# Other routing groups and a finer first expert in a fused attention and mixture-of-experts kernel

**Profiler page.** How to read it: one execution, slowest core, us unless ns; L and a number is a source line. 1 busy time by engine, 2 the same in 40 slices (tenths; PEclk the granted TensorE clock), 3 DMA queues, 4 the chain that set the end, 5 groups by cost and what they waited for, 6 DMA issues and landing times.

```text
span 367.6 us, 9486 instructions
## 1 busy us (share of the span) xinstructions
PE 340.2 (93%) x3863; PEld 292.0 (79%) x3863; DVE 230.6 (63%) x518; ACT 159.9 (43%) x349; POOL 116.2 (32%) x139
## 2 busy tenths in 40 slices
PE   5899999999999998788999999999999999899970
PEld 5688888888888786648999999999999998654350
DVE  6686678677877877846575757575767571414170
ACT  1255455445544663215555555555555551111160
POOL 2786454578847944620001010101010101200000
PEclk9999999999999999789999999999999999999995
DMA  7799998999655611149999595454527469999458
GB/s 132 143 218 289 240 282 212 226 220 252 139 110 118 146 33 37 58 120 324 395 341 316 199 317 207 140 204 147 203 96 244 132 204 356 395 393 390 171 207 308
DMA packets 109644, 79.61 MB, mean 217 GB/s; under 512 B 78894, under 2 KB 102719, under 8 KB 109600
## 3 DMA queue, kind: packets, MB, share of 16 engines
q1 hardware_dynamic: 103744, 72.62, 65.6%
q10 hardware_dynamic: 3808, 3.67, 3.5%
q0 software_dynamic: 2048, 2.70, 2.1%
HBM read 68.15 MB, written 13.51 MB: 222 GB/s over the span
## 4 chain that ended last, share of the span: by engine, by line
PE 76%; DMA 8%; DVE 7%; issue 4%; POOL 2%; ACT 0%; SPq 0%; DVEq 0%; POOLq 0%; ACTq 0%
PE bank L1601 18%; PE bank L1642 18%; PE bank L1405 7%; PE bank L1433 6%; DMA home<-in_moe_w_dram 5%; PE bank L1440 3%; PE bank L1426 3%; PE bank L1335 3%; PE bank L1345 2%; PE bank L1367 2%; PE bank L1326 2%; DVE am L1061 2%; PE bank L1356 2%; PE bank L1540 2%; DVE home L1300 2%
## 5 line engine op out<-in xcount | busy, mean ns | idle before, releaser
L676 POOL DMA_INDIRECT slot_logits<-Lg,idu x16 | 15.3, 956 | 145.4 <-DVE Lg L1189 143.0
L1601 PE MATMUL bank<-xgTp_low,w1p_high 128*128 128x224 f32 x192 | 53.8, 280 | 1.6 <-issue 1.6
L1642 PE MATMUL bank<-hTp_high,w2p_low 128*128 128x224 f32 x192 | 53.3, 278 | 0.0
L1642 PE MATMUL bank<-hTp_low,w2p_high 128*128 128x224 f32 x192 | 52.7, 274 | 0.0
L1601 PE MATMUL bank<-xgTp_high,w1p_low 128*128 128x224 f32 x192 | 52.7, 274 | 0.0
L1601 PE MATMUL bank<-xgTp_high,w1p_high 128*128 128x224 f32 x192 | 52.6, 274 | 0.0
L1642 PE MATMUL bank<-hTp_high,w2p_high 128*128 128x224 f32 x192 | 52.5, 273 | 0.0
L1168 DVE TENSOR_TENSOR w2p_low<-w2s,w2p_high 128x1536 fp32r<-128x1536 f32 x16 | 28.1, 1754 | 32.2 <-ACT w2p_high L737 32.2
L1061 DVE TENSOR_TENSOR am<-bank,upper 128x512 f32<-128x512 f32 x48 | 30.9, 686 | 22.9 <-PE bank L1405 22.8
L1601 PEld LDWEIGHTS bank<-xgTp_low,w1p_high 128*128 128x128 f32 x192 | 36.8, 192 | 1.8 <-issue 1.8
L1642 PEld LDWEIGHTS bank<-hTp_high,w2p_low 128*128 128x128 f32 x192 | 36.9, 192 | 0.6 <-issue 0.6
(11 more groups left out here) (226 smaller groups left out, 697.9 us busy)
## 6 DMA issues: line engine op xcount, KB each, us to landing
w1s<-in_moe_w_dram SPq DMA_DIRECT2D x8, 1536.0 KB, 6.7
w2s<-in_moe_w_dram SPq DMA_DIRECT2D x8, 1536.0 KB, 6.9
home<-in_moe_w_dram SPq DMA_DIRECT2D x5, 1536.0 KB, 15.0
rin<-in_r_dram SPq DMA_DIRECT2D x48, 96.0 KB, 3.6
kin<-in_k_dram SPq DMA_DIRECT2D x24, 192.0 KB, 4.2
vin<-in_v_dram SPq DMA_DIRECT2D x24, 192.0 KB, 3.7
out_dram<-home SPq DMA_DIRECT2D x11, 384.0 KB, 4.6
w1s<-in_moe_w_dram SPq DMA_DIRECT2D x6, 512.0 KB, 5.0
```

The costliest lines, as they stand in the source:

```text
L676: g.indirect_dma_start(out=l_d, out_offset=bass.IndirectOffsetOnAxis(ap=idu[e % 2][j][0:n, :], axis=0), in_=Lg[0:n, j, e, :], in_offset=No ...
L1601: last = T.matmul(bank[2 + f // 2][:, (f % 2) * T1:(f % 2 + 1) * T1], w1p[part_w][:, kk, f * P:(f + 1) * P], xgTp[part_x][:, kk, :], start ...
L1642: last = T.matmul(out_y, w2p[part_w][:, f, kk * P:(kk + 1) * P], hTp[part_h][:, f, :], start=(f == 0 and i == 0), stop=(f == NF - 1 and i ...
```

**Timings so far.**

| what | value |
|---|---|
| time, median of 3 runs | 372.48 us (369.34 to 372.92) |
| the profiled execution's own time | 369.42 us |
| its span | 367.6 us |
| PE busy | 340.2 us (93%) |
| DVE busy | 230.6 us (63%) |
| ACT busy | 159.9 us (43%) |
| POOL busy | 116.2 us (32%) |
| chain that ended last, by engine | PE 76%, DMA 8%, DVE 7%, issue 4%, POOL 2% |

**Reference program.**

```python
def reference(**kw):
    x = attn(r, k, v, w, u)         # (4, 8, 768, 48) -> rows x: (3072, 384)
    x = moe(x, w_skip, w_gate, w1, w2)
    return soft_moe(x, phi, s_w1, s_w2)

def attn(r, k, v, w, u):            # per batch and head, step by step
    y[t] = r[t] @ (state + (u * k[t]) outer v[t])
    state = w * state + k[t] outer v[t]

def moe(x, w_skip, w_gate, w1, w2): # 8 experts, 384 -> 1024 -> 384
    do = x @ w_skip > 0             # rows that are not chosen stay as they are
    e = argmax(x @ w_gate); g = softmax(x @ w_gate)[e]
    return x + do * g * (relu(x @ w1[e]) @ w2[e])

def soft_moe(x, phi, w1, w2):       # 8 experts with 4 slots each
    logits = x @ phi
    slots = softmax(logits, over rows).T @ x
    out = [relu(slots[e] @ w1[e]) @ w2[e] for e in experts]
    return softmax(logits, over slots) @ out
```

**Patch.** The groups become 6, 6, 6, 4 and 2 tiles instead of 6, 6, 4, 4 and 4. The third group is ranked three steps behind its end instead of four (in step 21 for tiles 12 to 17; before, in step 20 for tiles 12 to 15); its first two scatters stand in step 23 and its other four behind the loop. The fourth group's `choose` and `one_hot` move out of steps 22 and 23 to behind the loop, and the gate logits of tiles 20 and 21 from behind the loop into step 23. Counting (`count`) becomes a function of its own and stands later; the overflow flag is worked out behind the maximum of the logits. The first expert's rows are turned, and split in high and low, in three blocks of 128 columns in three banks, each with its own signal, where one signal stood for all.

```diff
     PIECES = 3
-    GROUPS = ((0, 6), (6, 12), (12, 16), (16, 20), (20, 24))
-    RANKED = 4
+    GROUPS = ((0, 6), (6, 12), (12, 18), (18, 22), (22, 24))
+    RANKED = (10, 16, 21)
+    SCATTERED = (12, 18, 23)
     STORES = ((0, 1), *((t, t + 2) for t in range(1, NT - 1, 2)), (NT - 1, NT))
...
-        p_tot = p_yT[:, 0:E]
+        p_tot = bank[0][:, 0:E]
         IN_LOOP = 3
...
             return next((q for q, (lo, hi) in enumerate(GROUPS) if hi + offset == step), None)
+
+        def ranked_at(step):
+
+            return RANKED.index(step) if step in RANKED else None
...
             return bank[6][0:(P, T1B)[j], j * P:(j + 1) * P]
+
+        def p_first(kk):
+
+            return bank[(0, 1, 6)[kk]][:, 0:T1]
...
                     for i in range((hi - lo + 1) // 2):
-                        if t == hi + 6 + i:
+                        if t == SCATTERED[q] + i:
                             pool.wait_ge(blank_st, 16 * (E * T1 // P // BLANK))
...
             for q, (lo, hi) in enumerate(GROUPS):
-                left = [x for x in range(lo, hi) if q >= IN_LOOP or hi + 6 + (x - lo) // 2 >= NT]
+                left = [x for x in range(lo, hi) if q >= IN_LOOP or SCATTERED[q] + (x - lo) // 2 >= NT]
                 if left:
...
                     copy_xT(t - 2)
+                if t == NT - 1:
+                    copy_pair(LAST - 1)
+                    copy_pair_back(LAST - 1)
                 if group_of(t, 3) is not None:
...
                     copy_pair((t - 3) // 2)
-                if group_of(t, RANKED) is not None:
-                    copy_ranks(group_of(t, RANKED))
+                if ranked_at(t) is not None:
+                    copy_ranks(ranked_at(t))
                 if t in W1_AT:
                     w1_high(0, W1_AT.index(t))
+            exp_gates(IN_LOOP)
             copy_xT(NT - 2)
             copy_xT(NT - 1)
-            copy_pair(LAST - 1)
             copy_pair(LAST)
-            copy_pair_back(LAST - 1)
             copy_pair_back(LAST)
...
             def rows_high(e):
-                act.wait_ge(xgT_mm, e + 1)
+                if e == 0:
+                    for kk in range(KD):
+                        act.wait_ge(xgT_mm, kk + 1)
+                        high(xgTp[HI][:, kk, :], p_first(kk), xg_hi)
+                    return
+                act.wait_ge(xgT_mm, KD + e)
                 high(xgTp[HI][:, 0:2, :], bank[0][:, 0:2 * T1].rearrange("p (k t) -> p k t", t=T1), xg_hi)
...
                 lo, hi = GROUPS[q]
-                n, side = hi - lo, q % 2
+                n = hi - lo
                 V.tensor_tensor(oh_r[:, 0:n, :], io("rev").unsqueeze(1).to_broadcast([P, n, E]), g_first[:, 0:n].unsqueeze(2).to_broadcast([P, n, E]),
...
                     V.tensor_copy(oh_own[:, 0:n, :], oh[:, 0:n, :])
+                link(V.tensor_scalar(ebase[:, lo:hi], g_first[:, 0:n], -float(T1), E * T1 + BIG, ALU.mult, ALU.add))
+
+            def count(q):
+                n, side = GROUPS[q][1] - GROUPS[q][0], q % 2
                 link(V.tensor_reduce(g_add, oh[:, 0:n, :].rearrange("p c e -> p e c"), AX, ALU.add))
                 V.tensor_tensor(tot[1 - side][:, :], tot[side][:, :], g_add, ALU.add).then_inc(cum_ready, 1)
-
-                link(V.tensor_scalar(ebase[:, lo:hi], g_first[:, 0:n], -float(T1), E * T1 + BIG, ALU.mult, ALU.add))
...
                     scale_r(t + 1)
-                if t == NT - 2:
-                    choose(IN_LOOP)
                 if t % NC + 1 < NC:
...
                     add_own(t - 1)
-                if t == NT - 1:
-                    one_hot(IN_LOOP)
+                if t == GROUPS[IN_LOOP - 1][1] + 3:
+                    one_hot(IN_LOOP - 1)
+                    count(IN_LOOP - 1)
                 dve.wait_ge(rku_ready, 2 * t + 2)
...
                     link(V.tensor_copy(xt[:, :, IC], io("tok")))
-                for piece, step in ((choose, 2), (one_hot, 3), (weigh, 4), (place, 5), (spill, 5), (mask, 7)):
+                for piece, step in ((choose, 2), (one_hot, 3), (count, 3), (weigh, 4), (place, 5), (spill, 5), (mask, 7)):
                     q = group_of(t, step)
-                    if q is not None and q < IN_LOOP and (q, piece) != (IN_LOOP - 1, mask):
+                    if q is not None and (q < IN_LOOP - 1 or q == IN_LOOP - 1 and piece is choose):
                         piece(q)
+                if t == GROUPS[IN_LOOP - 1][1] + 3:
+                    weigh(IN_LOOP - 1)
+                if t == GROUPS[IN_LOOP - 1][1] + 4:
+                    place(IN_LOOP - 1)
+                    spill(IN_LOOP - 1)
+            choose(IN_LOOP)
+            one_hot(IN_LOOP)
             add_own(NT - 1)
...
             place(IN_LOOP)
+            count(IN_LOOP)
             mask(IN_LOOP - 1)
...
             spill(IN_LOOP + 1)
-
-            dve.wait_ge(total_mm, 1)
-            link(V.tensor_reduce(most[:, :], p_tot, AX, ALU.max))
-            V.tensor_single_scalar(ov_flag[:, :], most[:, :], float(T1), ALU.is_gt).then_inc(flag_ready, 1)
             mask(IN_LOOP + 1)
...
             for i in range(2):
+                if i == 1:
+                    count(IN_LOOP + 1)
                 dve.wait_ge(lmT_mm, i + 1)
...
             V.tensor_scalar(ssb[:, 0:P], ident[:, :], M["0"][:, 0:1], None, ALU.mult).then_inc(m0_ready, 1)
+
+            dve.wait_ge(total_mm, 1)
+            link(V.tensor_reduce(most[:, :], p_tot, AX, ALU.max))
+            V.tensor_single_scalar(ov_flag[:, :], most[:, :], float(T1), ALU.is_gt).then_inc(flag_ready, 1)
...
             def rows_low(e):
-                dve.wait_ge(xg_hi, 2 * e + 1)
+                if e == 0:
+                    for kk in range(KD):
+                        dve.wait_ge(xg_hi, kk + 1)
+                        low(xgTp[LO][:, kk, :], p_first(kk), xgTp[HI][:, kk, :]).then_inc(xg_lo, 1)
+                    return
+                dve.wait_ge(xg_hi, KD + 2 * e - 1)
                 low(xgTp[LO][:, 0:2, :], bank[0][:, 0:2 * T1].rearrange("p (k t) -> p k t", t=T1), xgTp[HI][:, 0:2, :])
-                dve.wait_ge(xg_hi, 2 * e + 2)
+                dve.wait_ge(xg_hi, KD + 2 * e)
                 low(xgTp[LO][:, 2, :], bank[1][:, 0:T1], xgTp[HI][:, 2, :]).then_inc(xg_lo, 1)
...
                 c = t % NC
+                if t == NT - 1:
+                    x_T(t - 2)
                 pe.wait_ge(aT_ready, t + 1)
...
                             last.then_inc(A_mm, 1)
+                if ranked_at(t - 1) is not None:
+                    pe.wait_ge(rk_ready, ranked_at(t - 1) + 1)
                 if t >= 4 and t % 2 == 0:
...
                     back(t - 1)
-                if t >= 2:
+                if 2 <= t < NT - 1:
                     x_T(t - 2)
+                if t == NT - 1:
+                    pe.wait_ge(st_ready, t // NC * (NC - 1) + c)
+                    gate_pair(LAST - 1)
                 pe.wait_ge(v_in[t % 3], 16 * (t // 3 + 1))
...
                     pe.wait_ge(lg_ready, 2 * ((t - 4) // 2 + 1))
-                if group_of(t - 1, RANKED) is not None:
-                    pe.wait_ge(rk_ready, group_of(t - 1, RANKED) + 1)
                 if c + 1 < NC:
...
                                     start=(m == 0), stop=(c == 0 and m == 1), tile_position=(0, h % 2 * HS))
+                if t == NT - 1:
+                    pair_T(LAST - 1)
                 if c >= 1:
...
                 last.then_inc(y_mm, 1)
-                if c + 1 < NC:
+                if c + 1 < NC and t < NT - 2:
                     pe.wait_ge(st_ready, t // NC * (NC - 1) + c + 1)
-                if group_of(t, RANKED) is not None:
-                    ranks(group_of(t, RANKED))
+                if ranked_at(t) is not None:
+                    ranks(ranked_at(t))
                 if t >= 3 and t % 2 and t < NT - 1:
                     gate_pair((t - 3) // 2)
+            back(NT - 1)
             ranks(IN_LOOP)
-            back(NT - 1)
             x_T(NT - 2)
             x_T(NT - 1)
-            gate_pair(LAST - 1)
             gate_pair(LAST)
-            pair_T(LAST - 1)
             pair_T(LAST)
...
             ranks(IN_LOOP + 1)
-            pe.wait_ge(cum_ready, len(GROUPS))
-            T.matmul(p_tot, ones[:, :], tot[len(GROUPS) % 2][:, :], start=True, stop=True).then_inc(total_mm, 1)
...
                     o = bank[0][:, kk * T1:(kk + 1) * T1] if kk < 2 else bank[1][:, 0:T1]
+                    if e == 0:
+                        o = p_first(kk)
                     for m, n in ((0, P), (1, T1B)):
                         last = T.transpose(o[:, m * P:m * P + n], xg[0:n, e, m, kk * P:(kk + 1) * P], ident[0:n, 0:n])
-                last.then_inc(xgT_mm, 1)
+                    if e == 0 or kk == KD - 1:
+                        last.then_inc(xgT_mm, 1)
...
             logit_tiles(range(4, G4)).then_inc(lmT_mm, 1)
-            warm_up(4, p_b)
+            pe.wait_ge(cum_ready, len(GROUPS))
```

(4 more changed lines are left out.)

**Effect.** The kernel now needs 0.85% less time.

| kernel | median, us | range | runs |
|---|---|---|---|
| before, beside the changed one | 370.59 | 369.34 to 372.92 | 10 |
| changed | 367.85 | 367.07 to 368.90 | 10 |

The ratio is 0.9915 with a 95% interval of 0.9891 to 0.9939, so 3.15 us of 370.6 (2.3 to 4.0). The two profiled executions took 369.42 and 367.45 us, 1.97 apart (spans 367.6 and 365.6 us). PE is busy for 339.5 us after (93%), DVE for 231.0 (63%), ACT for 159.7 (44%), POOL for 116.2 (32%); in the chain that ended last (the work traced back from the last instruction) PE has 81%, DVE 7%, DMA 6%, issue 2%.

What follows compares the result with a forecast made beforehand. The prediction took POOL's scatters to bound the hand-over, then S0 ahead of the turning, with a full PE in the experts. Gains of 0.9 and 1.2 us, given as about 2.2, took 372.48 to 370.3 us, range 367.5 to 372.6.

Steps and rivals of the forecast that it cites:

- The end is set by POOL's scatters: Hand-over from loop to experts: POOL's scatters set its end; first near 141, last about 155.2, 2.6 us sooner.
- S0's chain starts from the last group's mask: Ahead of the turning: the mask S0's chain starts from moves little, so the turning starts near 163.2, 0.9 us gained.
- the late count and the flag: In S0's chain behind the loop: counting and the overflow flag, now worked out later, add an estimated 0.4 us.
- Not all of that reaches PE: Before the turning: S0 ended at 162.87, 1.2 us before the rows came, so not all the scatters' 2.6 us reaches PE.
- The split saves 1.2 us: From the turning's start to the first product, 2.44 us before: working by thirds saves 1.2 us.
- The two terms of the prediction: Hand-over to the experts: 0.9 us from the turning's earlier start and 1.2 us from the split, given as about 2.2.
- its other side: Behind the loop: flag's read-back and late count delay the exponentials, S0 ends over 2 us later, longer ranking delays step 21; 373.5 us.

**Why the prediction fell short: the chain was read nearly right, the clock was left out.**

The prediction was 2.2 us (0.6%), with a chance of 0.82 on a change within 1%; measured are 3.15 us (0.85%, interval 0.61 to 1.09%), just clear of the forecast and of no change. The time of 367.85 us lies at the lower edge of the range, 367.5 to 372.6.

The main cause of the measured outcome is that the experts' first product comes 2.67 us sooner in the profile (163.84 instead of 166.51). Of this, 1.56 us come from the turning (PE's transposes of the first expert's rows), which starts sooner, and 1.11 us from the split in three blocks, which hands the first block on early. The prediction had 2.2 us for the two, and the two profiled executions are 1.97 us apart. What is gained beyond that lies, as far as the runs show, in the kernel before: PE's idle time ahead of the first product, 1.64 us there and 0.53 in the changed kernel, was followed in part of its executions by a fall of TensorE's clock. This second part is shown on the kernel before; that it is worth about 1 us in the changed one is inferred.

So two steps failed. The split was priced at 1.2 us, by the length of its chain alone and with nothing for the clock; by itself it took 2.1 us off the kernel before. And S0 (the sum that PE takes over the rows outside the experts, ahead of the turning) was put 0.4 us later, where it came 0.35 us sooner.

- **The end is set by POOL's scatters, the first near 141, the last near 155.2: right.** They were issued at 141.34 and 155.51 us, the last 2.29 us sooner. With the old groups put back into the changed code the last scatter went to 157.94 and the first product came 1.26 us later, at 165.10.
- **S0's chain starts from the last group's mask, which moves little; the late count and the flag make it 0.4 us later, so the turning starts near 163.2, 0.9 us gained: the step with the wrong sign.** S0 started at 158.43 us instead of 158.78, and the turning at 162.51, 1.56 us sooner than before. The 0.4 us was a fair estimate: with the old groups put back into the changed code the exponentials that S0 needs came 0.48 us later than in the kernel before. But the mask does move: it is done at 153.08 us instead of 154.07, and the product that spreads the maximum comes 0.68 us sooner (155.69 instead of 156.37; with the old groups put back 156.40, so it is the new groups that do it). This pays for the late flag almost whole, the exponentials being 0.09 us later. And before, S0 was not waiting for them: PE was still at filler products until 158.85, which stand behind that product in its queue and came sooner with it.
- **Not all of that reaches PE, S0 stands before the turning: right, but it is nearly a tie.** In the changed kernel the turning starts right behind S0, with the rows there about 0.6 us before. With S0 cut to half its products the turning came at 162.87, not sooner, as the rows landed only then.
- **The split saves 1.2 us: right for the chain, 1.11 measured, too small for the time.** With the split undone in the changed kernel the distance from turning to first product went back from 1.33 to 2.45 us. The split alone, on the kernel before, brought the first product 1.19 us sooner and the time down by 2.1 us (ratio 0.9943, 0.9913 to 0.9974); the rest of the change without the split gave 1.3 us (0.9966, 0.9942 to 0.9990). The two ratios multiply to 0.9909, against 0.9915 for the whole change, so the gains add up. By these figures most of the surplus lies with the split (2.1 us against 1.2 predicted, 1.3 against 0.9 for the rest), but the intervals are too wide to show that by themselves.
- **What the prediction left out: the clock behind the gap.** The prediction read one profile, with the clock at 1.00 from 164 us on, and put the clock at nothing. In a second profile of the same kernel, which took 370.65 us, PE stood idle for 1.64 us, began the expert's products, and the granted clock (the share of the full rate of 2.4 GHz) then fell to 0.50 (1.2 GHz) from about 167 to 170.4 us; the products ran 0.215 us apart instead of 0.11, and 1.70 us were lost. The same gap of 1.64 us was followed by no such fall in the first profile, nor in that of the changed kernel with the split undone. With filler products in the two gaps, which shorten no chain, the kernel before took 369.23 us median instead of 370.94 (ratio 0.9964, 0.9945 to 0.9984), and none of ten executions took over 369.94, where 22 of 36 of the kernel as it was took 370.5 or more. The Trainium skill, "TensorE: Matmul & The Clock Gate", in the section on the HAM clock gate, describes a gate with two states, half rate and full rate; the traces agree, with 0.50 and 1.00 as the levels. Its section "HAM oscillation — how this bites in real kernels" tells of waits for data between bursts of products after which the next burst starts at the lower rate. This trace agrees in part: the rate did fall behind a wait, but the burst began at the full rate, 0.11 us per product, and went to 0.215 about 1 us later, and the wait was shorter than those in the page's example.
- **The base.** The 372.48 us that the 2.2 were taken from was a median of three, two of them among the slowest of the kernel before; 370.59 is the median of ten. The two terms of the prediction, 0.9 and 1.2, add up to 2.1 rather than 2.2, and the 373.5 us of its other side is not added up from terms.

Open: how often the clock still falls behind the gap in the changed kernel. Its ten executions span 367.07 to 368.90 us, the three slowest at clocks of 0.974 to 0.975; its profile, and those of the split alone and of the old groups in the changed code, show 1.00 from 160 us to 350, but a late rise within S0 (as in the profile with the split undone, where S0 took 4.97 us instead of 4.15) would look alike in the times. Open too is why the same gap is followed by a fall in one execution and not in another, what sets the slowest few of the kernel before (372.2 to 372.9 us) apart, and the 0.53 us by which the soft layer's last loads took longer in the profiled pair.

**What to carry to other kernels.**

Before you put a price on shortening a chain, look at the spread of the times beside the mean granted clock: where slow executions have the lower clock, as here, one profile shows only one of several heaps of times, and a gap on PE ahead of a long run of products may cost more than its length: here 1.64 us of idle time were followed in one execution by another 1.70 us lost to the clock. Compare the mean clock within one kernel only: the changed kernel's ten lie at 0.974 to 0.980, within the range of the slow heap of the kernel before (0.972 to 0.981), and in its profile the clock is low ahead of S0 (0.50 from 152 to 158 us) and in the soft layer (0.74 from 350 to 364), not in the experts. Handing a small first block on early shortens the chain and the gap at once; fillers in the gaps give little but the second part, here 0.36%. And when an engine starts something later than its data, look at what stands before it in that engine's own queue before you call the data late.

**What the runs showed of the hardware that was not expected.**

- In one profile of the kernel before, the granted clock fell after PE had begun to work again: idle until 166.03 us, at full rate until about 167, at half rate until 170.4. In the other profile of the same program it stayed at 1.00 there.
- The time at which the clock rises again behind the loop differs too: S0, the same 48 products, took 4.09 us in one profile of the kernel before, 4.67 in the other, and 4.97 with the split undone in the changed kernel, where the stretch from 158 to 160 us ran at 0.50.
- The rows' way back is no constant: the second transfer that the first expert needs landed in 2.6 us when issued at 161.4 us (kernel before) and in 3.3 and 4.1 us when issued at 158.6 and 158.7 us (changed kernel, and with S0 cut to half).
